# A fused attention, gating and channel-mixing kernel: k's column maxima broadcast inside w_out's second tile, a new order at a batch's end, and another instruction form on VectorE

## The edit

The broadcast of the next batch's second pair of k maxima (`kmax_B(n, 1)`) moves from behind `qT(n, 1)` into the second tile of w_out, ahead of its last quarter. ScalarE then takes exp of k's pair 2 ahead of reading out that tile, and of k's pair 3 ahead of q's pair 2; VectorE and GpSimd take the subtractions in a matching order. At the batch's end the transpose of q's pair 3 goes to PSUM slot 2 instead of 0 and stands ahead of kv(n, 3); TensorE waits for its low half to be written ahead of the fourth `y` transpose (which uses the same banks); VectorE writes it two places earlier. On VectorE, the operations that read and write SBUF alone and were a `tensor_tensor` (a low half, the gate's product) or a `tensor_scalar` (the sum of q plus epsilon) become a `scalar_tensor_tensor` with the same result. In the hunk that is shown cut (`w2_l` and what follows it), `sub` becomes `sub_sbuf` at every use on two SBUF operands (w_ch2's low half, the low halves of the mixing block's operands).

```diff
@@ -51,7 +51,7 @@
 U_SLOT = (1, 2, 0, 1)
 G_SLOT = (2, 0, 1, 2)
 YT_SLOT = (0, 2, 0, 2)
-QT_SLOT = (1, 1, 1, 0)
+QT_SLOT = (1, 1, 1, 2)
 Y_TILE = (0, 1, 4, 2, 3)
 Y_BANK = (0, 1, 6, 5, 4)
 X_SLOT = (1, 0, 3, 1)
@@ -790,7 +790,7 @@
                                   start=False, stop=l)
                 last.then_inc(gate_done.sem, 1)
 
-            def y_t(b, m, inner=None):
+            def y_t(b, m, n=None):
 
                 if m == 0:
                     pe.wait_ge(gs_ready.sem, gs_ready.done(b, 1))
@@ -805,8 +805,10 @@
                            start=(part is xT_hi), stop=False)
                 cols = slice(m * P, (m + 1) * P)
                 for kk in range(KT):
-                    if kk == 1 and inner is not None:
-                        inner()
+                    if m == 1 and kk == 1 and n is not None:
+                        kmax_T(n, 1)
+                    if m == 1 and kk == 3 and n is not None:
+                        kmax_B(n, 1)
                     if m == 0 and kk < 3:
                         pe.wait_ge(gl_ready.sem, gl_ready.done(b, kk))
                     elif m == 0:
@@ -1041,10 +1043,9 @@
                 if not last:
                     qT(n, 0, (gs_ready.sem, gs_ready.done(b, 2)))
                 y_t(b, 0)
-                y_t(b, 1, None if last else lambda: kmax_T(n, 1))
+                y_t(b, 1, n)
                 if not last:
                     qT(n, 1, (qTl_ready.sem, qTl_ready.done(n, 0)))
-                    kmax_B(n, 1)
                 y_t(b, 2)
                 y_t(b, 3)
                 if not last:
@@ -1056,14 +1057,16 @@
                     qT(n, 2)
                 y(b, 2)
                 if not last:
+                    qT(n, 3)
                     kv(n, 3)
-                    qT(n, 3, (yl_ready.sem, yl_ready.done(b, 1)))
                     x(n, 0)
+                    pe.wait_ge(qTl_ready.sem, qTl_ready.done(n, 3))
                 for i in range(3, TT):
                     y(b, i)
                 if not last:
-                    for m in range(1, KT):
-                        x(n, m, (yl_ready.sem, yl_ready.done(b, 2)) if m == 2 else None)
+                    x(n, 1, (yl_ready.sem, yl_ready.done(b, 1)))
+                    x(n, 2, (yl_ready.sem, yl_ready.done(b, 2)))
+                    x(n, 3)
                 if first:
                     pe.wait_ge(s_lo["u"], 1)
                     pe.wait_ge(s_lo["v"], 1)
@@ -1470,12 +1473,13 @@
                     ub0_h()
                 if first:
                     act.wait_ge(s_lo["u"], 1)
+                if not last:
+                    k_exp(n, 2)
                 y_t_out(b, 1, first)
                 if not last:
                     qT_h(n, 1)
+                    k_exp(n, 3)
                     q_exp(n, 2)
-                    k_exp(n, 2)
-                    k_exp(n, 3)
                 if first:
                     act.wait_ge(s_lo["v"], 1)
                 y_t_out(b, 2, first)
@@ -1487,13 +1491,14 @@
                 if not last:
                     kv_h(n, 2)
                 y_h(b, 0)
+                if not last:
+                    qT_h(n, 2)
                 y_h(b, 1)
                 if not last:
-                    qT_h(n, 2)
+                    qT_h(n, 3)
                 y_h(b, 2)
                 if not last:
                     kv_h(n, 3)
-                    qT_h(n, 3)
                     x_h(n, 0)
                 for i in range(3, TT):
                     y_h(b, i)
@@ -1775,11 +1780,11 @@
                 if not last:
                     v_lo_(n, 2)
                     v_lo_(n, 3)
+                    k_lo_(n, 2)
                     q_sub(n, 2)
-                    k_lo_(n, 2)
-                    q_mul(n, 2)
                     q_sub(n, 3)
                     k_lo_(n, 3)
+                    q_mul(n, 2)
                     q_mul(n, 3)
                 for m in range(KT):
                     mix_out(b, m)
@@ -1846,7 +1851,7 @@
 
             def vn_lo4(b):
                 dve.wait_ge(vnh_ready.sem, vnh_ready.done(b, 4))
-                sub(vn_hi[SR:P, 4], vn_full[SR:P, 4], vn_hi[SR:P, 4]).then_inc(vnl4_ready.sem, 1)
+                sub_sbuf(vn_hi[SR:P, 4], vn_full[SR:P, 4], vn_hi[SR:P, 4]).then_inc(vnl4_ready.sem, 1)
 
             def kv_inv(b, p):
@@ -1881,12 +1886,17 @@
                 dve.wait_ge(qexp_ready.sem, qexp_ready.done(b, p))
                 ve.tensor_reduce(qsum[:, p], per_head(qfull(b, p)), AX.X, ALU.add).then_inc(qsum_ready.sem, 1)
                 dve.wait_ge(qsum_ready.sem, qsum_ready.done(b, p))
-                ve.tensor_scalar(qsume[:, p], qsum[:, p], EPS_SM, None, ALU.add).then_inc(qsume_ready.sem, 1)
+                ve.scalar_tensor_tensor(out=qsume[:, p], in0=qsum[:, p], scalar=EPS_SM, in1=qsum[:, p], op0=ALU.add,
+                                        op1=ALU.max).then_inc(qsume_ready.sem, 1)
                 dve.wait_ge(qsume_ready.sem, qsume_ready.done(b, p))
                 ve.reciprocal(qinv[:, p], qsume[:, p]).then_inc(qinv_ready.sem, 1)
 
             def sub(o, a, hi):
                 return ve.tensor_tensor(o, a, hi.bitcast(F32), ALU.subtract)
+
+            def sub_sbuf(o, a, hi):
+                return ve.scalar_tensor_tensor(out=o, in0=a, scalar=1.0, in1=hi.bitcast(F32), op0=ALU.mult,
+                                               op1=ALU.subtract)
 
             def qT_l(b, p):
                 dve.wait_ge(qTh_ready.sem, qTh_ready.done(b, p))
@@ -1958,11 +1968,12 @@
                                         in1=halves(bias_h[:, :]), op0=ALU.mult, op1=ALU.add
                                         ).then_inc(gs_ready.sem, 1)
                 dve.wait_ge(gs_ready.sem, gs_ready.done(b, m))
-                ve.tensor_tensor(g_full[:, m], g_full[:, m], tmp_u[:, m % 2], ALU.mult).then_inc(gf_ready.sem, 1)
+                ve.scalar_tensor_tensor(out=g_full[:, m], in0=g_full[:, m], scalar=1.0, in1=tmp_u[:, m % 2],
+                                        op0=ALU.mult, op1=ALU.mult).then_inc(gf_ready.sem, 1)
 
             def g_l3(b):
                 dve.wait_ge(gh_ready.sem, gh_ready.done(b, 3))
-                sub(g_lo[:, 3], g_full[:, 3], g_hi[:, 3]).then_inc(gl3_ready.sem, 1)
+                sub_sbuf(g_lo[:, 3], g_full[:, 3], g_hi[:, 3]).then_inc(gl3_ready.sem, 1)
 
             def y_l(b, i):
                 j = Y_TILE[i]
@@ -2038,24 +2049,24 @@
             def w2_l(g):
                 s = g % 2
                 dve.wait_ge(w2h_ready.sem, w2h_ready.done(g))
-                sub(w2_lo[:, s], w2_full[:, s], w2_hi[:, s]).then_inc(w2l_ready.sem, 1)
+                sub_sbuf(w2_lo[:, s], w2_full[:, s], w2_hi[:, s]).then_inc(w2l_ready.sem, 1)
...
@@ -2147,28 +2158,29 @@
                     k_max(n, 3)
                     qT_l(n, 0)
                     k_colmax(n, 1)
-                    q_max(n, 2)
                     if first:
                         v4_l()
                     k_sub(n, 2)
                     k_sub(n, 3)
+                    q_max(n, 2)
                     qT_l(n, 1)
+                    q_max(n, 3)
                     q_sum(n, 2)
-                    q_max(n, 3)
                     q_sum(n, 3)
                     kv_inv(n, 2)
                     kv_l(n, 2)
                 else:
                     ub0_l()
                 y_l(b, 0)
+                if not last:
+                    qT_l(n, 2)
+                    kv_inv(n, 3)
+                    qT_l(n, 3)
                 y_l(b, 1)
                 if not last:
-                    qT_l(n, 2)
+                    kv_l(n, 3)
                 y_l(b, 2)
                 if not last:
-                    kv_inv(n, 3)
-                    kv_l(n, 3)
-                    qT_l(n, 3)
                     x_l(n, 0)
                 y_l(b, 3)
                 y_l(b, 4)
```

More of the change, by code:

```diff
@@ L2045, in ub0_l @@
                 ops = slice(OP_T1, OP_T4 + 1)
-                sub(ub_lo[:, ops].rearrange("p o k n -> p (o k) n"), r_buf[0][:, :, 0, :],
+                sub_sbuf(ub_lo[:, ops].rearrange("p o k n -> p (o k) n"), r_buf[0][:, :, 0, :],
                     ub_hi[:, ops].rearrange("p o k n -> p (o k) n")).then_inc(ub0l_ready.sem, 1)
@@ L2052, in ub_l @@
                 if op == OP_T1:
-                    last = sub(ub_lo[:, op], t_st[:, T_AT[op]], ub_hi[:, op])
+                    last = sub_sbuf(ub_lo[:, op], t_st[:, T_AT[op]], ub_hi[:, op])
                 elif op == OP_B22:
-                    last = sub(ub_lo[:, op], r_buf[s][:, 2:4, 1, :], ub_hi[:, op])
+                    last = sub_sbuf(ub_lo[:, op], r_buf[s][:, 2:4, 1, :], ub_hi[:, op])
                 else:
                     ops = slice(OP_B11, OP_B21 + 1)
-                    last = sub(ub_lo[:, ops].rearrange("p o k n -> p (o k) n"), r_buf[s][:, :, 0, :],
+                    last = sub_sbuf(ub_lo[:, ops].rearrange("p o k n -> p (o k) n"), r_buf[s][:, :, 0, :],
                                ub_hi[:, ops].rearrange("p o k n -> p (o k) n"))
```

## The computation

```python
# attention; q, k, v: (batch 8, heads 8, tokens 576, 64)
q_s = exp(q - max(q, axis=-1));  q_s = q_s / (sum(q_s, axis=-1) + 1e-9)
k_s = exp(k - max(k, axis=2));   k_s = k_s / (sum(k_s, axis=2) + 1e-9)
kv = einsum('bhsd,bhse->bhde', k_s, v)
x = einsum('bhsd,bhde->bhse', q_s, kv)       # -> (8, 576, 512)
# gating block
h = x @ w_in                                 # 512 -> 1024
h = 0.5 * h * (1 + tanh(c * (h + 0.044715 * h**3)))
u, v = split(h)
v_n = (v - mean(v)) / sqrt(var(v) + 1e-6) * g_ln
v_s = einsum('ts,bsd->btd', w_sg, v_n) + b_sg
y = x + (u * v_s) @ w_out
# mixing block
w = y + (y over tokens, through U (576x32) and V (32x576))
out = w + relu(w @ w_ch1) @ w_ch2            # 512 -> 2048 -> 512
```

## Where the time went without the edit

| | |
|---|---|
| time before, median of 3 runs | 1427.16 us (1426.01 to 1427.4) |
| the profiled execution's own time | 1429.15 us |
| its span in the trace | 1426.4 us |
| TensorE (PE) busy | 1376.7 us, 97% of the span |
| VectorE (DVE) busy | 940.8 us, 66% |
| ScalarE (ACT) busy | 678.1 us, 48% |
| GpSimd (POOL) busy | 695.8 us, 49% |
| TensorE's granted clock, mean | 0.994 of full |
| chain that ended last | PE 84%, DVE 7%, POOL 4%, ACT 2%, the rest 1% or less each |

### Its profile

How to read it: one execution, slowest core, us unless ns; L and a number is a source line. 1 busy time by engine, 2 the same in 40 slices (tenths; PEclk the granted TensorE clock), 3 DMA queues, 4 the chain that set the end, 5 groups by cost and what they waited for, 6 DMA issues and landing times.

```text
span 1426.4 us, 20578 instructions
## 1 busy us (share of the span) xinstructions
PE 1376.7 (97%) x7545; PEld 1207.4 (85%) x7545; DVE 940.8 (66%) x1497; ACT 678.1 (48%) x1124; POOL 695.8 (49%) x504
## 2 busy tenths in 40 slices
PE   4999999999999999999999999999999999999997
PEld 4898989899998989898888888888888888888886
DVE  7777968787777878663345556745675565755554
ACT  5655555565555556543344334443354333543332
POOL 6583636364463736342484454734565345633320
PEclk9999999999999999999999999999999999999999
DMA  7523131313232232122432311141111511112111
GB/s 189 126 47 98 38 92 35 85 40 86 57 68 75 55 88 53 36 89 64 161 89 69 116 53 60 59 147 60 60 40 50 177 45 45 60 47 102 59 45 59
DMA packets 202558, 107.87 MB, mean 76 GB/s; under 512 B 138560, under 2 KB 179648, under 8 KB 201472
## 3 DMA queue, kind: packets, MB, share of 16 engines
q1 hardware_dynamic: 198464, 106.06, 26.0%
q10 hardware_dynamic: 4032, 0.98, 0.4%
HBM read 88.12 MB, written 18.87 MB: 75 GB/s over the span
## 4 chain that ended last, share of the span: by engine, by line
PE 84%; DVE 7%; POOL 4%; ACT 2%; issue 1%; SPq 1%; ACTq 1%; DMA 0%; DVEq 0%
PE psum L749 16%; PE psum L993 9%; PE psum L995 9%; PE psum L994 9%; PE psum L927 7%; PE psum L930 7%; PE psum L929 7%; PE psum L737 3%; PE psum L739 3%; PE psum L738 3%; PE psum L724 2%; DVE qT_lo L1889 1%; POOL q_full L1630 1%; PE psum L918 1%; PE psum L919 1%
## 5 line engine op out<-in xcount | busy, mean ns | idle before, releaser
L1615 POOL TENSOR_TENSOR w_lo<-w_full,w_hi 128x768 fp32r<-128x768 f32 (+1 forms) x72 | 177.5, 2468 | 160.7 <-ACT w_hi L1175 160.0
L2099 DVE TENSOR_TENSOR r_buf<-psum,r_buf 128x512 f32<-128x512 f32 x260 | 178.8, 689 | 79.6 <-PE psum L995 72.7
L993 PE MATMUL psum<-hid_hi,w_hi 128*128 128x512 f32 x576 | 225.4, 391 | 0.2 <-DVE hid_lo L2071 0.2
L995 PE MATMUL psum<-hid_hi,w_lo 128*128 128x512 f32 x576 | 224.3, 389 | 0.0
L994 PE MATMUL psum<-hid_lo,w_hi 128*128 128x512 f32 x576 | 224.1, 389 | 0.0
L1175 ACT ACTIVATE hid_full<-psum 128x512 f32<-128x512 f32 x128 | 76.9, 601 | 231.7 <-PE psum L930 231.7
L927 PE MATMUL psum<-ub_hi,w_hi 128*128 128x512 f32 x448 | 176.2, 393 | 0.0
L930 PE MATMUL psum<-ub_hi,w_lo 128*128 128x512 f32 x448 | 174.5, 390 | 0.0
L929 PE MATMUL psum<-ub_lo,w_hi 128*128 128x512 f32 x448 | 174.4, 389 | 0.0
L1402 ACT ACTIVATE hid_hi<-hid_full 128x512 fp32r<-128x512 f32 x128 | 79.7, 632 | 145.3 <-DVE hid_full L2089 118.1
L2071 DVE SCALAR_TENSOR_TENSOR hid_lo<-hid_full,hid_hi 128x512 fp32r<-128x512 f32 x128 | 92.6, 724 | 58.3 <-ACT hid_hi L1402 58.2
(11 more groups left out here) (174 smaller groups left out, 3368.3 us busy)
## 6 DMA issues: line engine op xcount, KB each, us to landing
w_full<-in_moe_w_ch SPq DMA_DIRECT2D x40, 512.0 KB, 3.6
w_full<-in_moe_w_ch SPq DMA_DIRECT2D x40, 256.0 KB, 2.7
v_full<-in_v SPq DMA_DIRECT2D x64, 128.0 KB, 2.7
u_scratch<-us SPq DMA_DIRECT2D x32, 256.0 KB, 2.0
r_buf<-u_scratch SPq DMA_DIRECT2D x16, 512.0 KB, 9.1
out_dram<-obuf SPq DMA_DIRECT2D x8, 1024.0 KB, 7.4
k_full<-in_k SPq DMA_DIRECT2D x62, 128.0 KB, 2.7
q_full<-in_q SPq DMA_DIRECT2D x60, 128.0 KB, 2.6
```

Source lines behind the costliest of these rows:

```text
L993: mm(o, w2_hi[:, s, r, wc], hid_hi[:, s, r, ch], start=(fresh and r == 0), stop=False)
L995: last = mm(o, w2_lo[:, s, r, wc], hid_hi[:, s, r, ch], start=False, stop=(full and r == 1))
L1615: return nc.gpsimd.tensor_tensor(o, a, hi.bitcast(F32), ALU.subtract)
L2099: ve.tensor_tensor(r[:, n, ch, :], psum[:, n, :], r[:, n, ch, :], ALU.add).then_inc(e_ready.sem, 1)
```

## Forecast, written ahead of the run

The prediction took TensorE, busy for 97% of the span, to bound the kernel. From 1427.2 us it took 10.5 us (1.5 us in each of seven batches) and 0.5 us in the start-up, giving 1416 us, range 1412 to 1422.

## Measured

Change in run time: -0.74%.

| | before | after |
|---|---|---|
| time, median of 4 runs | 1427.2 us (1426.01 to 1427.4) | 1416.76 us (1415.1 to 1417.81) |
| ratio to before, 95% interval | | 0.9926 (0.9914 to 0.9938) |
| the profiled execution's span | 1426.4 us | 1416.0 us |
| TensorE busy / VectorE busy | 1376.7 / 940.8 us | 1375.5 / 941.8 us |

What follows compares the result with a forecast made beforehand.

Steps and rivals of the forecast that it cites:

- something would be left: Batch end, wait for q's low half ahead of x's second product: about 0.4 us of 1.4 us expected to remain.
- the second wait: Batch end, TensorE's 0.5 us wait for kv's low half ahead of kv's last pair: should go with k's earlier broadcast.
- the new form makes VectorE lighter: VectorE's sum plus epsilon and gate's product: some 25 us of its time go, nearly all behind TensorE's work.
- The 0.5 us counted for it in the sum: Start-up: 0.5 us taken off the time for VectorE's new instruction form.
- the first wait: Batch end, TensorE's 1.4 us wait for q's low half ahead of x's second product: about 0.4 us left.
- The way to the other side: New wait ahead of fourth y transpose and broadcast inside w_out tile: 0.7 us net loss per batch, ending at 1432 us.

## Looking back

### Why the prediction was right in its time, and wrong in two of its steps

The predicted time (1416 us, 1412 to 1422) held: 1416.76 us was measured, with a ratio of 0.9926 (0.9914 to 0.9938). In what follows, q and k are prepared two heads at a time, in pairs 0 to 3; kv is the product of k and v, x that of q and kv; and of each operand of a matmul ScalarE writes a high half and VectorE or GpSimd then a low half.

**The main cause.** In each of the seven batches that prepare a next one, TensorE stood for 1.4 us ahead of x's second product, because VectorE wrote the low half of q's pair 3 behind the low half of kv's pair 3, for which it first sat idle 0.70 us until ScalarE had written the high one. This is shown alone: the kernel before, with only the two halves of q put ahead of those of kv on ScalarE and on VectorE, took 1415.86 us (0.9919 of before, 0.9901 to 0.9937), the full gain of the change. The prediction named this cause, VectorE's order, and was right. It was right also that something would be left: x's third product now waits 0.3 us for a y subtraction on VectorE's queue, where 0.4 us was expected.

**TensorE's new order and the PSUM slot were not needed for the gain.** The prediction put the gain down to TensorE's transpose of q standing ahead of kv's last pair as well. In the kernel with the two swaps TensorE's order and the slots are those of before, and all of the gain was there. What that order does add is cover: with the new order and slot of the batch end alone, without the earlier broadcast and the new form (1416.65 us), the 0.5 us wait for kv's low half vanished too, because the transpose of q now stands in the time in which it is written. By the length of a batch (75.36 us with it, 75.11 us with the two swaps alone, 76.90 us before) this cover won nothing beyond the swaps.

**The step that failed: "the second wait should go, since q's sums of pair 3 come earlier when k's maxima are broadcast earlier".** The wait did go, but because of TensorE's new order, and the cause named made it longer when it stood alone. The sums did begin some 0.25 us earlier against TensorE's work, but the earlier broadcast with its order of exponentials and scalings, alone, made the kernel slower: 1430.33 us, ratio 1.0021 (1.0012 to 1.0031), and the wait for kv's low half rose from 0.5 to 1.0 us. Its order has GpSimd scale q's pair 2 just when VectorE adds epsilon to pair 3's sums; that addition of ten columns then lasts until GpSimd is done, 1.11 us instead of 0.17. With the addition left out, the same kernel took 1423.11 us (0.997 of before, 0.996 to 0.998) and the wait was 0.2 us or less, so what the step lacked is this hold. In the whole change the same delay turns up as 0.4 us in each batch ahead of the transpose of q's pair 3, where nothing was foreseen: the addition lasts 1.12 us there, and GpSimd stands idle for its result for 0.35 us before it scales pair 3.

**The step that failed on VectorE: "the new form makes VectorE lighter", by some 25 us.** The prediction compared the gate's product (968 ns) with an operation of the same width in the new form (754 ns) and put the difference down to the form. But that one reads one operand from PSUM. With the new form alone the gate's product took 970 ns, and after the whole change 988 ns; VectorE is busy for 941.8 us instead of 940.8. The fastest single product is 757 ns in either form, and what lengthens the mean is GpSimd running beside it: before the change the three products with no GpSimd operation beside them took 0.76 us each, the other 29 from 0.76 to 2.43 us. The form alone took 1427.11 us, ratio 0.9995 (0.9985 to 1.0004). The 0.5 us counted for it in the sum is too small for these runs to show or to exclude, but the lighter VectorE that it was to come from is not there. The Trainium skill, in "SBUF — State Buffer", section "Who interferes with whom", states that a VectorE instruction with two SBUF inputs contends with a GpSimd instruction that reads SBUF, and that the second one to come is blocked for the whole of the first. By that rule the exchange could not help, since the new form has two SBUF inputs in all these places, even in the addition, which had one; the traces agree (0.17 us with GpSimd idle, 1.11 us ending with GpSimd's operation, in either form). For the old form of the addition the same section names another way into contention, the mode in which `tensor_scalar` uses both ports; the trace shows that it is held, and not by which mode.

**Why the sum still came out.** The terms per batch were 1.0 us for the first wait and 0.5 for the second, 1.5 together; the length of a batch fell by 1.30 us (76.90 to 75.60). Left-over waits were 0.3 + 0.4 us and not 0.4, which makes the sum too large. Against that, a wait costs more than its listed idle time: taking away the one of 1.44 us brought the starts of the two matmuls around it 1.68 us nearer. Seven times 1.30 us are 9.1 us, and not 10.5. The two profiled spans lie 10.4 us apart because the one of before has 1.3 us more in the second part of the kernel, where its clock was at the lower level for 3.4 us and that of the changed kernel was not. How much of this is in the medians of the launches is not on record. So the sum fits the medians (10.4 us) better than it fits the batches, which won 1.4 us less than it had put down for them, and that closeness is in part luck.

**The way to the other side** that the prediction named, a stop of TensorE at the broadcast inside the w_out tile, did not occur: no such wait stands in the batches. But that part of the change did cost time alone, by way of GpSimd and VectorE, and not by what TensorE does.

### What to carry to other kernels

Look at what stands in an engine's queue ahead of the operation that TensorE waits for: if the engine sits idle there for another one, and its product is wanted later, the awaited operation belongs in front. Here one swap on each of two engines was worth 0.8%, as much as the whole change of order on four engines. When a tiny operation has a mean far above its smallest duration, look at what runs beside it at its end, before choosing another form for it. And an order that has two engines work at once on data in SBUF can cost more than it wins; test each part of a change of order alone: here the batch end's gain hid that the earlier broadcast lost 0.2% by itself. Before a microsecond is put down to a change, compare the clock of the two profiles as well.

### What was not expected of the hardware

- The ten-column addition on VectorE lasts between 0.17 and 2.38 us (median 0.53) in the kernel before. In all 32 cases it either took 0.17 us with GpSimd idle, or ended within 0.05 us behind the end of a GpSimd operation that ran beside it. The reciprocal of the same ten columns lay between 0.216 and 0.219 us in all 32 cases, with GpSimd running or not.
- `scalar_tensor_tensor` with both inputs in SBUF is held just as `tensor_tensor` is: 757 ns at least and 2429 ns at most for the gate's product in the new form, 757 and 2432 ns in the old.
- Taking away a wait of TensorE that was listed at 1.44 us brought the starts of the matmuls around it 1.68 us nearer.
- Between profiles of the same work the second part of the kernel took 791.8 or 793.1 us, as a stretch of 3.4 us at the lower clock stood in it or not.
